# Reordering the work of a two-MLP kernel around the borders of its halves

**Profiler page.** How to read it: one execution, slowest core, us unless ns; L and a number is a source line. 1 busy time by engine, 2 the same in 40 slices (tenths; PEclk the granted TensorE clock), 3 DMA queues, 4 the chain that set the end, 5 groups by cost and what they waited for, 6 DMA issues and landing times.

```text
span 1446.0 us, 20285 instructions
## 1 busy us (share of the span) xinstructions
PE 1297.7 (90%) x6016; PEld 1069.6 (74%) x6016; DVE 1129.4 (78%) x1753; ACT 1218.9 (84%) x1956; POOL 977.1 (68%) x716
## 2 busy tenths in 40 slices
PE   2699999999999999999999999999999999999876
PEld 1577777777877777777777877777787777787765
DVE  7757987777887777888777798777788777788877
ACT  3468898888889898889889889898888989888876
POOL 6387686767868676676867768676786867644422
PEclk9899999999999999999999999999999999999988
DMA  6300010000000000000000001000000000000000
GB/s 184 111 1 31 1 42 1 11 30 11 30 0 11 30 11 30 11 30 0 11 30 11 30 0 41 0 11 30 11 30 0 11 30 11 1 12 1 1 11 12
DMA packets 12256, 31.57 MB, mean 22 GB/s; under 512 B 1220, under 2 KB 7490, under 8 KB 11712
## 3 DMA queue, kind: packets, MB, share of 16 engines
q1 hardware_dynamic: 11936, 31.19, 6.7%
q10 hardware_dynamic: 288, 0.00, 0.0%
HBM read 24.89 MB, written 6.29 MB: 22 GB/s over the span
## 4 chain that ended last, share of the span: by engine, by line
issue 37%; POOL 29%; DVE 11%; PE 11%; ACT 8%; DMA 1%; POOLq 1%; SPq 1%; ACTq 0%; DVEq 0%
POOL work L264 10%; POOL prod L174 7%; POOL mix_sum L162 5%; POOL g_lo L257 5%; PE acc L411 4%; DVE g L559 2%; ACT g L308 2%; POOL mixed L158 2%; POOL mix_sum L174 1%; DVE hid L537 1%; DVE work L543 1%; DVE work L530 1%; DVE work L598 1%; PE hid L384 1%; ACT L308 1%
## 5 line engine op out<-in xcount | busy, mean ns | idle before, releaser
L264 POOL TENSOR_TENSOR work<-work 128x512 f32<-128x512 f32 x256 | 331.2, 1294 | 224.7 <-ACT work L349 224.7
L257 POOL TENSOR_TENSOR g_lo<-g,g_hi 128x512 fp32r<-128x512 f32 x256 | 329.4, 1297 | 222.7 <-ACT g_hi L316 221.4
L411 PE MATMUL acc<-down,work 128*128 128x192 f32 x2048 | 385.8, 333 | 29.2 <-DVE work L543 29.2
L411 PEld LDWEIGHTS acc<-down,work 128*128 128x128 f32 x2048 | 346.6, 193 | 67.2 <-DVE work L543 40.5
L384 PE MATMUL hid<-in_hi,up_hi 128*128 128x512 f32 x512 | 247.4, 483 | 92.9 <-DVE work L598 76.0
L594 DVE TENSOR_TENSOR work<-work,hid 128x512 f32<-128x512 f32 x256 | 175.2, 684 | 163.8 <-ACT work L349 163.4
L559 DVE TENSOR_TENSOR g<-hid,g 128x512 f32<-128x512 f32 x256 | 172.3, 688 | 115.1 <-ACT g L308 114.0
L344 ACT ACTIVATE work<-hid,neg 128x512 f32<-128x512 f32 x256 | 197.6, 772 | 46.6 <-PE hid L388 46.6
L316 ACT CAST g_hi<-g 128x512 fp32r<-128x512 f32 x256 | 158.0, 617 | 65.7 <-DVE g L559 64.4
L386 PE MATMUL hid<-in_hi,up_lo 128*128 128x512 f32 x512 | 204.7, 400 | 0.0
L385 PE MATMUL hid<-in_lo,up_hi 128*128 128x512 f32 x512 | 204.5, 399 | 0.0
(11 more groups left out here) (76 smaller groups left out, 1942.1 us busy)
## 6 DMA issues: line engine op xcount, KB each, us to landing
x_rows<-in_x SPq DMA_DIRECT2D x14, 960.0 KB
out<-res SPq DMA_DIRECT2D x16, 384.0 KB, 2.3
work<-in_moe_w_in SPq DMA_DIRECT2D x2, 1024.0 KB, 11.2
work<-in_moe_w_in SPq DMA_DIRECT2D x4, 512.0 KB, 11.7
taps<-in_weight_gen SPq DMA_DIRECT2D x16, 112.0 KB, 2.0
work<-in_moe_w_out SPq DMA_DIRECT2D x1, 1536.0 KB, 17.1
down<-in_moe_w_out SPq DMA_DIRECT2D x1, 1536.0 KB, 9.9
x_rows<-in_x SPq DMA_DIRECT2D x1, 768.0 KB
```

The source lines that it names most:

```text
L257: nc.gpsimd.tensor_tensor(g1_lo[:, cc, :], g1[:, cc % G_SLOTS, :], g1_hi[:, cc, :].bitcast(F32), ALU.subtract).then_inc(lo1_ready, 1)
L264: nc.gpsimd.tensor_tensor(quad[:, jj % W_SLOTS, :], quad[:, jj % W_SLOTS, :], lin[:, jj % A_SLOTS, :], ALU.add).then_inc(q_ready, 1)
L411: mm = nc.tensor.matmul(acc2[:, t // 2, t % 2 * D:(t % 2 + 1) * D], acts[:, t * P:(t + 1) * P], down2[:, c, :], start=(c == 0 and t % 2 == ...
```

**Old kernel.**

- median of 3 runs: 1446.19 us (1446.01 to 1448.31)
- profiled execution, its time / its span: 1447.78 / 1446.0 us
- TensorE (PE) busy: 1297.7 us, 90%
- ScalarE (ACT) busy: 1218.9 us, 84%
- VectorE (DVE) busy: 1129.4 us, 78%
- GpSimd (POOL) busy: 977.1 us, 68%
- mean granted TensorE clock: 0.987

**Task.**

```python
w = softmax(weight_gen, axis=-1)                # (B, S, 8 heads, 7 taps)
x = sum over k of w[..., k] * x_padded[s + k]   # causal mix, per head
h = x @ w_in1;  g = h - tanh(h);  x = g @ w_out1
h = x @ w_in2
P = a0 + a1*h + a2*h^2 + a3*h^3
Q = 1 + |b0|*|h| + |b1|*h^2
out = (P / (Q + 1e-6)) @ w_out2
```

**Patch.** The cast and the low part of the last tanh result of each half go behind the first reads (ScalarE) or the first addition (GpSimd) of MLP 2's chunks. The result's copy to `res` goes from the seventh to the fifth place of the first half. The taps' centring goes one place forward, their Exp into the tanh stretch, and their scaling on VectorE ahead of MLP 2's chunks. GpSimd's mixing steps move by one chunk, the last of them to the start of the second half. The left-over `down2` chunks stand behind product groups 0, 1, 2 of MLP 1 in place of 1, 2, 3. `corrected` stands ahead of the next numerator's first step for two more chunks of each half.

```diff
@@ -247,15 +247,20 @@
             pool.wait_ge(share_ready, 1)
             nc.gpsimd.memset(x_rows[:, 0:LOOK - TPB, :], 0.0).then_inc(cleared, 1)
 
+            def first_low(n, half, cc):
+                i = n * NC + half * HALF + cc
+                pool.wait_ge(hi1_ready, i + 1)
+                wait(pool, down1_done, i - HALF + 1)
+                nc.gpsimd.tensor_tensor(g1_lo[:, cc, :], g1[:, cc % G_SLOTS, :],
+                                        g1_hi[:, cc, :].bitcast(F32), ALU.subtract).then_inc(lo1_ready, 1)
+
             def body(n):
                 for half in range(2):
+                    if half == 1 and known(n, 1, NB - 1):
+                        mix_step_of(nc.gpsimd, n + 1, MIX_STEPS - 1)
                     for cc in range(HALF):
-                        if has1(n):
-                            i = n * NC + half * HALF + cc
-                            pool.wait_ge(hi1_ready, i + 1)
-                            wait(pool, down1_done, i - HALF + 1)
-                            nc.gpsimd.tensor_tensor(g1_lo[:, cc, :], g1[:, cc % G_SLOTS, :],
-                                                    g1_hi[:, cc, :].bitcast(F32), ALU.subtract).then_inc(lo1_ready, 1)
+                        if has1(n) and (cc < HALF - 1 or not has2(n - 1)):
+                            first_low(n, half, cc)
                     for cc in range(HALF):
                         if has2(n - 1):
                             j = (n - 1) * NC + half * HALF + cc
@@ -263,8 +268,10 @@
                             pool.wait_ge(hid2_read, j + 1)
                             nc.gpsimd.tensor_tensor(quad[:, jj % W_SLOTS, :], quad[:, jj % W_SLOTS, :],
                                                     lin[:, jj % A_SLOTS, :], ALU.add).then_inc(q_ready, 1)
-                        if half == 0 and known(n, 1, NB - 1):
-                            mix_step_of(nc.gpsimd, n + 1, MIX_FIRST + cc)
+                        if has1(n) and has2(n - 1) and cc == 0:
+                            first_low(n, half, HALF - 1)
+                        if half == 0 and known(n, 1, NB - 1) and cc >= 1:
+                            mix_step_of(nc.gpsimd, n + 1, MIX_FIRST + cc - 1)
                         if half == 1 and known(n, 0, NB - 2) and cc >= HALF - MIX_FIRST:
                             mix_step_of(nc.gpsimd, n + 2, cc - (HALF - MIX_FIRST))
 
@@ -284,6 +291,12 @@
                 act.wait_ge(turned, blk + 1)
                 nc.scalar.copy(in_hi[0][:, :], hid[:, 2, :]).then_inc(split1_hi, 1)
                 nc.scalar.copy(in_tail[0][0:D1, :], hid[0:D1, 3, :]).then_inc(split1_hi, 1)
+
+            def first_high(n, half, cc):
+                i = n * NC + half * HALF + cc
+                act.wait_ge(g1_ready, i + 1)
+                wait(act, down1_done, i - HALF + 1)
+                nc.scalar.copy(g1_hi[:, cc, :], g1[:, cc % G_SLOTS, :]).then_inc(hi1_ready, 1)
 
             def taps_exp(blk):
                 act.wait_ge(tap_step, 2 * blk + 2)
@@ -307,27 +320,24 @@
                             wait(act, lo1_ready, i - G_SLOTS + 1)
                             nc.scalar.activation(g1[:, cc % G_SLOTS, :], hid[:, cc % 4, :],
                                                  ACT.Tanh).then_inc(tanh_ready, 1)
+                        if has1(n) and 1 <= cc and (cc < HALF or not has2(n - 1)):
+                            first_high(n, half, cc - 1)
                         if has1(n) and has2(n - 1) and cc == HALF:
                             nc.scalar.preload_act_table_set("natural_log_exp_and_others")
-                        if has1(n) and cc >= 1:
-                            i = n * NC + half * HALF + cc - 1
-                            act.wait_ge(g1_ready, i + 1)
-                            wait(act, down1_done, i - HALF + 1)
-                            nc.scalar.copy(g1_hi[:, cc - 1, :], g1[:, (cc - 1) % G_SLOTS, :]).then_inc(hi1_ready, 1)
                         if half == 0 and has2(n - 1):
                             if cc == 2:
                                 act.wait_ge(down1_done, n * NC)
                                 nc.scalar.copy(in_hi[1][:, :], acc1[:, 0, :]).then_inc(split2_hi, 1)
                                 nc.scalar.copy(in_tail[1][0:D1, :], acc1[0:D1, 1, :]).then_inc(split2_hi, 1)
-                        if half == 0 and has2(n - 2) and cc == 6:
+                        if half == 1 and known(n, 0, NB - 2) and cc == 6:
+                            taps_exp(n + 2)
+                        if half == 0 and has2(n - 2) and cc == 4:
                             act.wait_ge(down2_done, (n - 1) * NC)
                             wait(act, stored, 16 * (n - 2))
                             nc.scalar.copy(res[:, :].rearrange("p (i t) -> p i t", i=2),
                                            acc2[:, :, 0:2 * D]).then_inc(res_ready, 1)
                     if isinstance(n, int) and n == 0 and half == 0:
                         taps_exp(1)
-                    if half == 1 and known(n, 0, NB - 2):
-                        taps_exp(n + 2)
                     if isinstance(n, int) and n == 0 and half == 0:
                         weight_high(1, raw_up, raw2_in)
 
@@ -350,6 +360,8 @@
                                                  scale=root[:, 6:7]).then_inc(hid2_read, 1)
                         if half == 1 and cc == 0 and has1(n + 1):
                             input_high(n + 1)
+                        if has1(n) and has2(n - 1) and cc == 0:
+                            first_high(n, half, HALF - 1)
                         if old:
                             jo = (jj - 1) % A_SLOTS
                             act.wait_ge(q_ready, j)
@@ -433,8 +445,8 @@
                             else:
                                 pe.wait_ge(g1_ready, n * NC + half * HALF + cc - 3)
                             up(0, half * HALF + cc, hid[:, cc % 4, :], hid1_ready)
-                        if has2(left) and 1 <= cc <= LAG2:
-                            down2_chunk(left, left_c - LAG2 + cc - 1)
+                        if has2(left) and cc < LAG2:
+                            down2_chunk(left, left_c - LAG2 + cc)
                     if isinstance(n, int) and n == 0 and half == 0:
                         pe.wait_ge(down1_ready, 2)
                     if isinstance(n, int) and n == 1 and half == 0:
@@ -573,13 +585,15 @@
                                                         ALU.add).then_inc(in2_ready, 1)
                         if isinstance(n, int) and n == 0 and half == 0 and cc == 3:
                             taps_centre(1)
-                        if half == 1 and known(n, 0, NB - 2) and cc == 5:
+                        if half == 1 and known(n, 0, NB - 2) and cc == 4:
                             taps_centre(n + 2)
                     if isinstance(n, int) and n == 0 and half == 0:
                         taps_scale(1)
                         weight_tail_low(nc.vector, 1, raw_up)
                         weight_low(nc.vector, 1, raw_up)
                         mix(nc.vector, 1)
+                    if half == 1 and known(n, 0, NB - 2):
+                        taps_scale(n + 2)
                     for cc in range(HALF):
                         c = half * HALF + cc
                         if has2(n - 1):
@@ -587,12 +601,12 @@
                             if cc >= 2:
                                 quotient(n - 1, c - 2)
                                 scaled(n - 1, c - 2)
-                            if cc == HALF - 1:
+                            if cc in (2, HALF - 2, HALF - 1):
                                 corrected(n - 1, c - 2)
                             h, s = hid[:, cc % 2, :], num[:, c % S_SLOTS, :]
                             dve.wait_ge(hid2_read, j + 1)
                             nc.vector.tensor_tensor(s, s, h, ALU.mult).then_inc(s2_done, 1)
-                            if 2 <= cc < HALF - 1:
+                            if 2 < cc < HALF - 2:
                                 corrected(n - 1, c - 2)
                             dve.wait_ge(s2_done, j + 1)
                             nc.vector.scalar_tensor_tensor(out=s, in0=s, scalar=neg[:, 1:2], in1=h,
@@ -600,8 +614,6 @@
                         if half == 1 and cc == 0:
                             if has1(n + 1):
                                 input_low(n + 1)
-                        if half == 1 and cc == 1 and known(n, 0, NB - 2):
-                            taps_scale(n + 2)
 
             iterations(dve, body)
```

**Outcome.** Run time went down by 2.4%.

The changed kernel takes 1411.86 us (median of 4 runs, 1410.54 to 1412.73) against 1446.53 us for the kernel before beside it: ratio 0.9757, 95% interval 0.9742 to 0.9773. That is 34.7 us less.

What follows compares the result with a forecast made beforehand. The prediction took a ring of waits as the bound, TensorE waiting for VectorE and ScalarE for TensorE, with the pace-setter changing inside each half. 14 iterations x 2.7 us is 38 us, so 1409 us, range 1397 to 1432.

Steps and rivals of the forecast that it cites:

- The ring of waits: MLP 2's stretch: TensorE starts late, waiting 50.1 us in 900 us for the numerator, then makes ScalarE wait 25.8 us.
- The cast: Before MLP 2's first read: moving the last cast away brings numerator 0 and TensorE's third product group 0.5 to 0.8 us earlier, both halves.
- The scaling of the taps and `corrected`: Second half, VectorE: 1.3 us of scaling leaves the first quotient's path; first `corrected` about 1.7 us earlier, 12.0 us wait nearly goes.
- the fifth group starts when it did, and the chain to there keeps its length: MLP 1 at a half's start: moving `down2` forward swaps its order with the fourth group and gains nothing.
- the way that the prediction named for a slower end: Fourth group, 1.2 us later, holds up tanh and cast in both halves: 34 us, about 1461 us; chance of slower 0.07.
- The result's copy: Placed earlier in the first half, it gives some 0.3 us more.
- 2.7 us an iteration: Whole iteration: most of ScalarE's 2.4 us wait for TensorE, with 0.3 to 0.4 us of ScalarE's own.

**Why the prediction was right, and where its terms were off.**

Forecast were 1409 us, between 1397 and 1432; measured were 1411.86 us, 34.7 us less than before.

**The main cause.** In the stretch where MLP 2's chunks are worked off, TensorE runs without a gap from the first `down2` chunk on, and ScalarE, otherwise without a gap itself, has to wait for TensorE's products later in that run. The change makes that run start earlier: by 0.60 us in the first half (10.18 to 9.58 us after ScalarE's table load that opens the stretch) and by 1.66 us in the second (12.16 to 10.50 us). These stretches became 0.64 and 1.71 us shorter; the tanh stretches together did not (27.91 and 27.96 us). In all eight kernels of this case the stretch ends 17.8 to 17.9 us after that start (18.06 us once). So an iteration takes 83.6 us in place of 85.9, and 14.5 iterations make 31.4 us of it. Three parts do nearly all: the cast moved behind the first reads, the taps' scaling moved off VectorE's path to the first quotient, and `corrected` moved ahead of the next numerator. With these three put back and the rest of the change kept, the kernel took 1442.71 us beside 1446.40 us for the kernel before; with these three alone (and GpSimd's mixing steps moved to make room) it took 1415.18 us. In the second half 0.27 to 0.29 us an iteration came from the rest of the change, most likely from the taps' Exp, which no longer stands in front of the first read.

**The ring of waits was right.** The prediction said that TensorE starts late and then holds ScalarE, and that this wait of ScalarE, 25.8 us in 900 us, would mostly go. It fell to 7.6 us. With all three parts put back it was 25.9 us again. The sizes were too large: TensorE's run was to start about 1 us earlier in the first half and 1.9 us in the second; it started 0.60 and 1.66 us earlier.

**The cast: right.** Forecast was a first read 0.53 us earlier; it came 0.52 us earlier. Putting the cast back alone cost 0.49 us in the first half. In the second half it cost nothing, though the prediction counted it in both: there the second numerator releases the fourth product group of MLP 2 on TensorE (0.68 us of wait), and it hangs on reads that the cast precedes in either order.

**The scaling of the taps and `corrected`: the place right, the credit wrong.** The prediction let the first `corrected` of the second half come 1.7 us earlier and named only the scaling beside it, 1.3 us. It came 2.04 us earlier (11.42 to 9.38 us after the table load, start to start): the first quotient came 1.65 us earlier (9.57 to 7.92 us), and its new place in the order gave `corrected` the other 0.39 us. The scaling put back alone cost 1.23 us an iteration, and the kernel took 1428.34 us. The order of `corrected`, which the prediction's sum never named as a term of its own, cost 1.16 us an iteration when put back alone, 0.62 us in the first half and 0.54 us in the second, and the kernel took 1432.15 us.

**Costs do not add.** The three parts put back one by one cost 0.5, 1.2 and 1.2 us an iteration, 2.9 us in sum, but together 2.1 us (85.72 less 83.65). In the first half 0.49 us (cast) and 0.62 us (`corrected`) make together 0.63 us: both feed the same start of TensorE, which goes when the last one is ready.

**The step that failed: "the fifth group starts when it did, and the chain to there keeps its length".** This was said of the `down2` chunks left over from the half before, which the change places one group of MLP 1 earlier. The fifth group did start nearly when it did (7.28 us after the table load with the move, 7.15 us without). But MLP 1's fourth group starts 1.27 us later, ScalarE's tanh of it 0.63 us later (7.48 against 6.85 us after the table load), and in the first half VectorE has the split of MLP 2's input right behind that group's subtraction, which starts 0.62 us later in turn (8.71 against 8.09 us). With these chunks put back alone, the kernel took 1405.65 us, ratio 0.9708 against 0.9757, and the tanh stretches were 0.44 and 0.10 us shorter. So the way that the prediction named for a slower end was real, at 0.5 us an iteration and not 2.4 (34 us in 14 iterations).

**The result's copy: gained and lost again.** The prediction counted "some 0.3 us more" for its earlier place. In the changed kernel the first tanh stretch is only 0.06 us shorter on average (14.02 to 13.96 us); without the `down2` move it is 0.50 us shorter (13.52 us). Of what the change moves, only the copy and these chunks stand in that stretch, but that the copy's earlier place gives the 0.50 us was not tried by itself.

**Why 2.7 us an iteration became 2.3, and where luck helped.** With the `down2` chunks put back, an iteration is 2.8 us shorter than before (85.93 to 83.13 us), so the 0.5 us that this move costs more than make up the difference. The prediction's 14 x 2.7 us is 38 us, for 34.7 measured; the trace shows 31.4 us in 14.5 iterations. That the total still came so near is in part luck, since 4.0 us more lie behind the last table load, which no term of the sum counted.

**How the waits mislead.** The largest fall in the list of waits is TensorE's wait for the numerator, 50.1 to 14.5 us in 900 us, and much of it is the gap that the moved `down2` chunk fills. It is not what the kernel gained: with the chunk put back that wait was 35.5 us and the kernel was faster. The Trainium skill, "Perfetto Trace Analysis", section "Optimization Strategy", tells to find the gaps on the limiting engine and what releases them, and to make those dependencies start sooner or finish faster. That agrees with the three parts that paid here. Filling a gap, with its release unmoved, did not pay: 1405.65 us without it, 1411.86 us with it (ratios of 0.9708 and 0.9757 to the kernel before).

**What to carry to other kernels.**

Cut the trace where an engine changes its kind of work, and compare the lengths of the stretches before and after: a part of a change then shows in which stretch it pays, and to 0.1 us. In a stretch where one engine runs without a gap, what counts is the moment when that run can start; look there for the last of its inputs, and move everything else on the producing engines out of the way, behind the first use or into a place where they wait anyway. Filling an idle place of the busiest engine brought nothing here, since what ends the idle time stayed where it was, and it cost 0.5 us an iteration, since another result of the same engine came later.

**What the runs showed of the hardware that was not expected.**

One small operation of the taps' scaling, 128x32 f32 on VectorE, became longer by its new place. The line's own view of the changed kernel, and then of the kernel with the scaling back (duration in ns: least, median, most):

```profile
L502 DVE TENSOR_SCALAR tap_stat<-tap_stat x16: 180/847/850, 7.0 to 1142.2; 128x32 f32<-128x32 f32 x16
```

```profile
L502 DVE TENSOR_SCALAR tap_stat<-tap_stat x16: 181/181/297, 6.8 to 1164.2; 128x32 f32<-128x32 f32 x16
```

In the changed kernel it runs beside two subtractions of GpSimd and ends with them (723.91 + 0.85 is 724.76; GpSimd's pair ends at 722.17 + 2.56, which is 724.73):

```profile
723.91 0.85 DVE L502 TENSOR_SCALAR tap_stat<-tap_stat 128x32 f32<-128x32 f32 x1
```

```profile
722.17 2.56 POOL L254 TENSOR_TENSOR g_lo<-g,g_hi 128x512 fp32r<-128x512 f32 x2 [0.18 <-ACT g_hi L299]
```

So it does in 13 of the 14 iterations that scale in the new place: 840 to 850 ns, ending 0.04 us after a subtraction of GpSimd (in the first iteration it starts only 0.11 us ahead of such an end and takes 181 ns). With the scaling back in its old place GpSimd rests during it, and it takes 181 ns. It also takes 180 to 182 ns in the new place where GpSimd rests: so it is in 13 of 14 iterations with the cast, the scaling and `corrected` moved alone. The reduction of VectorE just ahead of it runs beside the same subtractions and keeps its length (0.38 us at 723.50, as at 748.87 in the kernel before). The 0.67 us cost nothing here, since VectorE idles 1.07 us right behind the scaling. No run changed GpSimd's work there alone, so the cause is read from these rows. The Trainium skill, "GPSIMD Engine Reference", names in its section "Specifications" the SBUF interfaces as shared with VectorE, with contention for VectorE instructions in a 2-port mode or with two SBUF inputs; this row fits the sharing, 847 against 181 ns; which of the two cases it is, no row shows.
